# A delta-rule recurrence with two MLP-like stages on one core: six chunks in flight instead of four, and another order of work on every engine

**Trace summary.** One profiled execution on the slowest core, in us unless ns is written; L12 is line 12 of the kernel. 1 busy time (PEld: TensorE's weight loads), 2 busy tenths in 40 slices (PEclk: granted clock), 3 DMA queues, 4 the chain that ended last, 5 costly groups with the idle time before them and its releaser, 6 DMA issues.

```text
span 1055.9 us, 27611 instructions
## 1 busy us (share of the span) xinstructions
PE 895.9 (85%) x10771; PEld 831.3 (79%) x10771; DVE 687.3 (65%) x1057; ACT 516.8 (49%) x889; POOL 520.5 (49%) x440
## 2 busy tenths in 40 slices
PE   2687878777777878767989989898999999999998
PEld 1576767666666767657979979798999999999998
DVE  6799999899989999879692672925533333333331
ACT  3587878678777878755341331414422322322320
POOL 4778787778778787437461341614322222222210
PEclk9899999999999999999999999999999999999999
DMA  8011111121211123013102020024110110110000
GB/s 291 3 39 48 47 54 43 35 62 33 62 35 61 34 62 107 17 69 115 58 15 76 0 89 0 15 97 146 57 46 16 30 45 15 30 45 15 30 23 23
DMA packets 36908, 55.13 MB, mean 52 GB/s; under 512 B 6464, under 2 KB 33344, under 8 KB 36800
## 3 DMA queue, kind: packets, MB, share of 16 engines
q1 hardware_dynamic: 36800, 53.59, 15.7%
HBM read 39.42 MB, written 14.16 MB: 51 GB/s over the span
## 4 chain that ended last, share of the span: by engine, by line
PE 38%; issue 22%; DVE 18%; POOL 17%; ACT 3%; DMA 0%; POOLq 0%; DVEq 0%; SPq 0%; ACTq 0%
PE bank L829 11%; PE bank L831 11%; PE bank L830 11%; POOL alo L1769 5%; DVE r L1256 3%; POOL nat L1760 3%; POOL beta_mask L1744 3%; POOL ksq L1739 2%; POOL ub_t L1776 1%; DVE turns L1252 1%; POOL nat L1763 1%; DVE r L1254 1%; DVE turns L1250 1%; DVE z L1264 1%; DVE wfull L1051 1%
## 5 line engine op out<-in xcount | busy, mean ns | idle before, releaser
L1694 ACT ACTIVATE h_hi<-bank 128x384 fp32r<-128x384 f32 x96 | 47.3, 492 | 147.9 <-PE bank L831 147.9
L1769 POOL TENSOR_TENSOR alo<-wfull,ahi 128x512 f16<-128x512 f32 x96 | 111.4, 1164 | 8.3 <-ACT ahi L1433 7.6
L1067 DVE TENSOR_TENSOR zt<-bank,const 128x512 f16<-128x512 f32 x144 | 98.9, 687 | 23.3 <-PE bank L647 21.1
L1382 DVE SCALAR_TENSOR_TENSOR h_lo<-bank,h_hi 128x384 fp32r<-128x384 f32 x96 | 53.3, 557 | 93.2 <-ACT h_hi L1694 93.2
L1433 ACT ACTIVATE trit<-bank 128x512 f16<-128x512 f32 x144 | 85.6, 594 | 32.5 <-PE bank L676 29.1
L829 PE MATMUL bank<-wtok,z 128*128 128x384 f32 x288 | 97.9, 340 | 2.7 <-DVE z L1264 2.6
L829 PE MATMUL bank<-xn_hi,w_hi 128*128 128x384 f32 x288 | 96.4, 335 | 3.6 <-issue 2.5
L830 PE MATMUL bank<-wtok,z 128*128 128x384 f32 x288 | 97.0, 337 | 0.0
L831 PE MATMUL bank<-wtok,z 128*128 128x384 f32 x288 | 96.9, 337 | 0.0
L831 PE MATMUL bank<-h_hi,w_lo 128*128 128x384 f32 x288 | 96.3, 334 | 0.0
L829 PE MATMUL bank<-h_hi,w_hi 128*128 128x384 f32 x288 | 96.3, 334 | 0.0
(11 more groups left out here) (173 smaller groups left out, 2868.7 us busy)
## 6 DMA issues: line engine op xcount, KB each, us to landing
kq<-k_tokens SPq DMA_DIRECT2D x24, 192.0 KB, 2.5
kq<-q_tokens SPq DMA_DIRECT2D x24, 192.0 KB, 2.5
vall<-v_tokens SPq DMA_DIRECT2D x4, 1152.0 KB, 11.8
vraw<-v_tokens SPq DMA_DIRECT2D x24, 192.0 KB, 3.4
x_attention<-y_t SPq DMA_DIRECT2D x24, 192.0 KB, 1.9
xn<-x_attention SPq DMA_DIRECT2D x4, 1152.0 KB, 5.9
x_second<-ut SPq DMA_DIRECT2D x24, 192.0 KB, 1.9
x<-x_second SPq DMA_DIRECT2D x8, 576.0 KB, 4.2
```

The costliest lines, as they stand in the source:

```text
L1067: v.tensor_tensor(first_half(zt[lv], lv), compact(bank_z, lv), mask, ALU.mult).then_inc(z_sb, 1)
L1382: v.scalar_tensor_tensor(h_lo[:, f, :], banks[2 + f % 3][:, 0:TB], 0.0, h_hi[:, f, :].bitcast(F32), ALU.max, ALU.subtract).then_inc(hlo_ok, 1)
L1694: a_.activation(h_hi[:, f, :], banks[2 + f % 3][:, 0:TB], ACT.Relu).then_inc(hhi_ok, 1)
L1769: g_.tensor_tensor(alo[o % RING][part], wfull[u % 2][:, :, :], ahi[o % RING][part], ALU.subtract)\
```

**Old kernel.**

| | before |
|---|---|
| median of 3 runs | 1057.99 us |
| profiled execution | 1057.72 us, span 1055.9 us |
| TensorE matmul busy | 895.9 us (85%) |
| VectorE (DVE) busy | 687.3 us (65%) |
| ScalarE (ACT) busy | 516.8 us (49%) |
| GpSimd (POOL) busy | 520.5 us (49%) |
| chain that ended last | PE 38%, issue 22%, DVE 18%, POOL 17%, ACT 3% |

**Computes.**

```python
k_n = k / (np.linalg.norm(k, axis=-1, keepdims=True) + 1e-06)
state = np.zeros((B, H, D, D))
for t in range(S):                                   # S = 768
    y[:, :, t] = np.einsum('bhd,bhde->bhe', q[:, :, t], state)
    v_old = np.einsum('bhde,bhd->bhe', state, k_n[:, :, t])
    state = state + beta_t * np.einsum('bhd,bhe->bhde', k_n[:, :, t], v[:, :, t] - v_old)
# then, on x = y by token:
theta = x @ w_theta
u = x + w_tok_r @ (x * cos(theta)) + w_tok_i @ (x * sin(theta))
x = u + relu(u @ w_ch)
x = x + relu(layernorm(x) * g @ w_ch1) @ w_ch2
```

**Modification.** Slot g now solves chunk g+1, inverts chunk g+2, prepares chunk g+3, transposes and scales chunk g+4 and squares the keys of chunk g+5, while the outputs of chunk g are finished: six chunks are in work. Every engine gets a new order. The hardware loop is gone: all slots are written out, from g = -5 to 22. ScalarE writes the outputs out of PSUM (`y_out`, VectorE before) and GpSimd scales v (`scaled_v`, ScalarE before) and forms the low half of the state (`state_lo`, VectorE before). One scale of q holds for all heads of a token, so that the factor of the output is one number per token. The float16 parts of k and q lie in five fields of 64 columns per head, so that GpSimd's `natural_lo` is one instruction for three, and `tt1` writes even and odd columns apart. ScalarE evicts the transposed halves (`tt_evict`, `stack`) as before. The loads and the stages behind A change only where they join this; beta is loaded at once.

```diff
-        def slots(eng, emit, before=lambda g: None, between=lambda c: None):
...
+        def do(op, n, *args):
+            if 0 <= n < STEPS:
+                op(n // NCH, n % NCH, *args)
+
+        def solve(op, n, *args):
+
+            if n < LAST:
+                do(op, n, *args)
...
+        FIRST, LAST = -5, STEPS - 1
...
+            def emit(g):
+                solve(outputs, g)
+                do(level_z, g + 2, 0)
+                do(level_tt, g + 1, 5)
+                solve(from_state, g + 1, 0, bank_r[0])
+                do(level_t, g + 2, 0)
+                do(level_tt, g + 2, 0)
+                do(transpose_q, g + 3)
+                do(level_z, g + 2, 1)
+                do(transposes, g + 3, 1)
+                solve(from_state, g + 1, 2, bank_y)
+                solve(first_solution, g + 1)
+                do(level_t, g + 2, 1)
+                do(level_tt, g + 2, 1)
+                do(gram, g + 3, 0)
+                do(level_z, g + 2, 2)
+                solve(residual, g + 1)
+                do(level_t, g + 2, 2)
+                solve(correction, g + 1)
+                do(level_tt, g + 2, 2)
+                do(level_z, g + 2, 3)
+                do(gram, g + 3, 1)
+                do(level_t, g + 2, 3)
+                do(gram, g + 3, 2)
+                do(level_z, g + 2, 4)
+                do(level_tt, g + 2, 3)
+                solve(new_state, g + 1)
+                do(level_t, g + 2, 4)
+                do(level_tt, g + 2, 4)
+                do(gram, g + 3, 3)
+                do(t1_transpose, g + 3)
+                do(level_z, g + 2, 5)
+                do(transposes, g + 4, 0)
...
+            pe.wait_ge(consts16, 3)
+            for g in range(FIRST, LAST):
...
+            def largest_q(b, o):
+                wait(dve, ksq_ok, b, NCH, o + 1)
+                v.tensor_reduce(norms[o % NCH][:, 2 * H:2 * H + 1], kq[o % RING][:, 1, :], AX.X, ALU.max,
+                                apply_absolute_value=True).then_inc(maxq_ok, 1)
 
...
 
                 i = o % RING
+                even, odd = (x[:, :, :].rearrange("p h (k two) -> p h k two", two=2)[:, :, :, e] for x, e in
+                             ((trit[i], 0), (trit[i], 1)))
+                a_odd = ahi[i][:, 0, :, :].rearrange("p h (k two) -> p h k two", two=2)[:, :, :, 1]
+                ident_even, ident_odd = (ident16[:, e::2] for e in range(2))
                 wait(dve, ahi_ok, b, 4 * NCH, 4 * o + 2)
-                v.tensor_tensor(trit[i][:, :, :], ahi[i][:, 0, :, :], over_heads(tt1_mask16[:, :], H), ALU.mult)\
-                    .then_inc(tt1_ok, 1)
-                wait(dve, tt1_ok, b, 2 * NCH, 2 * o + 1)
-                v.tensor_tensor(trit[i][:, :, :], trit[i][:, :, :], over_heads(ident16[:, :], H), ALU.add)\
-                    .then_inc(tt1_ok, 1)
+                v.tensor_copy(even, over_heads(ident_even, H)).then_inc(tt1_ok, 1)
+                v.tensor_tensor(odd, a_odd, over_heads(tt1_mask16[:, 1::2], H), ALU.mult).then_inc(tt1_ok, 1)
+                wait(dve, tt1_ok, b, 3 * NCH, 3 * o + 2)
+                v.tensor_tensor(odd, odd, over_heads(ident_odd, H), ALU.add).then_inc(tt1_ok, 1)
 
...
+            def y_scale(b, c):
                 wait(dve, y_ok, b, NCH, c)
-                v.tensor_scalar(fy[:, :], norms[c % NCH][:, H:2 * H], vmax[:, 2:3], 2.0**-10, ALU.mult, ALU.mult)\
+                v.tensor_tensor(fy[:, :], norms[c % NCH][:, H:H + 1], vmax[:, 2:3], ALU.mult)\
...
+            def emit(g):
+                do(z_evict, g + 2, 0)
+                solve(right_side, g + 1)
+                do(t_evict, g + 2, 0)
+                do(largest_q, g + 4)
+                do(z_evict, g + 2, 1)
+                do(y_scale, g + 1)
+                do(t_evict, g + 2, 1)
+                do(norm, g + 4)
+                do(z_evict, g + 2, 2)
+                solve(residual_of, g + 1)
+                do(masked, g + 3, 0)
+                solve(solution, g + 1)
+                do(z_evict, g + 2, 3)
+                do(masked, g + 3, 1)
+                do(t_evict, g + 2, 3)
+                do(masked, g + 3, 2)
+                do(z_evict, g + 2, 4)
+                do(tt1, g + 3)
+                solve(state_sum, g + 1)
+                do(masked, g + 3, 3)
+                do(z_evict, g + 2, 5)
+                do(sums, g + 5)
...
             def natural_hi(b, o):
-                i = o % NCH
                 wait(act, knq_ok, b, NCH, o + 1)
-                cast(nat[i][:, 0:3:2, :, 0:D], knq[:, :, :, :], nat_hi)
-                cast(nat[i][:, 1, :, 64:64 + D], knq[:, 0, :, :], nat_hi)
+                cast(nat[o % NCH][:, :, :].rearrange("p h (five w) -> p h five w", five=5)[:, :, 0:4:3, 0:D],
+                     knq[:, :, :, :].rearrange("p a h d -> p h a d"), nat_hi)
+
+            def second_hi(b, o):
+                wait(act, knq_ok, b, NCH, o + 1)
+                cast(nat[o % NCH][:, :, P:P + D], knq[:, 0, :, :], nat_hi2)
 
...
+            def y_out(b, c):
+                wait(act, fy_ok, b, NCH, c + 1)
+                wait(act, y_mm, b, NCH, c + 1)
+                wait(act, y_st[c % 2], b, 16 * NCH // 2, 16 * (c // 2))
+                a_.activation(y_t[c % 2][:, :], bank_y[:, 0:HD], ACT.Copy, scale=fy[:, 0:1]).then_inc(y_ok, 1)
...
+            def emit(g):
+                do(t1, g + 2)
+                do(stack, g + 3, 0)
+                do(tt_evict, g + 1, 5)
+                solve(y_out, g)
+                solve(right_hi, g + 1)
+                do(tt_evict, g + 2, 0)
+                do(a_hi, g + 2, 3)
+                do(stack, g + 3, 1)
+                do(square_root, g + 4)
+                solve(u1, g + 1)
+                do(tt_evict, g + 2, 1)
+                do(stack, g + 3, 2)
+                do(t_evict, g + 2, 2)
+                do(a_hi, g + 3, 0)
+                do(tt_evict, g + 2, 2)
+                do(natural_hi, g + 4)
+                solve(ub_high, g + 1)
+                do(second_hi, g + 4)
+                do(a_hi, g + 3, 1)
+                do(tt_evict, g + 2, 3)
+                do(a_hi, g + 3, 2)
+                do(tt_evict, g + 2, 4)
+                do(t_evict, g + 2, 4)
+                solve(state_hi, g + 1)
 
...
-                i = o % NCH
-                wait(pool, nat_hi, b, 2 * NCH, 2 * o + 2)
-                for a in (0, 2):
-                    lo = g_.tensor_tensor(nat[i][:, a, :, 64:64 + D], knq[:, a // 2, :, :], nat[i][:, a, :, 0:D],
-                                          ALU.subtract)
-                lo.then_inc(nat_lo, 1)
-                g_.tensor_tensor(nat[i][:, 1, :, 0:D], knq[:, 0, :, :], nat[i][:, 0, :, 0:D], ALU.subtract)\
-                    .then_inc(nat_lo, 1)
+                wait(pool, nat_hi, b, NCH, o + 1)
+                parts = nat[o % NCH][:, :, :].rearrange("p h (five w) -> p h five w", five=5)
+                g_.tensor_tensor(parts[:, :, 1:5:3, 0:D], knq[:, :, :, :].rearrange("p a h d -> p h a d"),
+                                 parts[:, :, 0:4:3, 0:D], ALU.subtract).then_inc(nat_lo, 1)
+
+            def scaled_v(b, c):
+                wait(pool, v_ld[c % RING], b, 16 * (NCH // RING), 16 * (c // RING + 1))
+                if b == 0 and c == 0:
+                    pool.wait_ge(vscale, 3)
+                wait(pool, r_ok, b, NCH, c)
+                g_.tensor_tensor(vs_t[:, :], vraw[c % RING][:, :], vmax[:, 3:4].to_broadcast([P, HD]), ALU.mult)\
+                    .then_inc(vs_ok, 1)
+
+            def state_lo(b, c):
+                if c == NCH - 1:
+                    return
+                wait(pool, shi_ok, b, NCH - 1, c + 1)
+                wait(pool, s_ok, b, NCH - 1, c + 1)
+                g_.tensor_tensor(s_lo[0:64, :], state[0:64, :], s_hi[0:64, :], ALU.subtract).then_inc(slo_ok, 1)
 
...
+            def emit(g):
+                do(a_lo, g + 2, 2)
+                do(squares, g + 5)
+                do(beta_masks, g + 3)
+                if g > -2:
+                    do(scaled_v, g + 2)
+                do(a_lo, g + 2, 3)
+                do(scaled, g + 4)
+                solve(times_beta, g + 1)
+                do(a_lo, g + 3, 0)
+                solve(ub_low, g + 1)
+                do(a_lo, g + 3, 1)
+                do(natural_lo, g + 4)
+                solve(state_lo, g + 1)
```

More of the change, by code:

```diff
@@ L58, in delta_mix_mlp @@
     LEVELS = 6
+    K_PARTS = (0, 64)
+    Q_PARTS = 192
+    NAT = 320
     TB = HD
@@ L122, in delta_mix_mlp @@
         ident4096 = sba("ident4096", [P, P], F16)
-        beta = [sba(f"beta{i}", [P, H], F32) for i in range(NCH)]
-        norms = [sba(f"norms{i}", [P, 2 * H], F32) for i in range(NCH)]
-        fy = sba("fy", [P, H], F32)
+        beta = sba("beta", [P, STEPS, H], F32)
+        fy = sba("fy", [P, 1], F32)
         vmax = sba("vmax", [P, 8], F32)
@@ L132, in delta_mix_mlp @@
                 inverse_buffers(i)
-        nat = [sba(f"nat{i}", [P, 3, H, P], F16) for i in range(NCH)]
+        nat = [sba(f"nat{i}", [P, H, NAT], F16) for i in range(NCH)]
```

(200 more changed lines are left out.)

123 lines of the change are left out of this document (10 added, 113 removed).

**Estimate beforehand.** Stage A was taken as bound by VectorE; slots shortened to 15.8 us save 34 us, the loop's turn some 8 us, two light slots cost 4 us: 38 us in sum, 1020 us, between 1000 and 1045 us.

**After the run.** The kernel now needs 3.0% more time.

The changed kernel took 1090.03 us (median of four runs, 1088.03 to 1094.35) against 1058.74 us for the kernel before beside it (median of four), a ratio of 1.0298 with a 95% interval of 1.0260 to 1.0335. It is 3.0% slower; the forecast was 3.6% faster.

What follows compares the result with a forecast made beforehand.

Steps and rivals of the forecast that it cites:

- What bounds stage A is VectorE, 16.4 us of 17.5: Amid stage A: VectorE, busy 93.4 of 100 us, is the bound, with about 16.4 us in a slot of 17.5 us.
- The triangle gets perhaps 0.5 us shorter: VectorE's two passes over the triangle, one of which takes 1.29 us: the change takes perhaps 0.5 us from them.
- Most of the 1.2 us of the scale factor goes: VectorE's scale factor in each slot: the change takes away most of its 1.2 us.
- VectorE falls to 13.5 us a slot: VectorE's slot: less state's low half (1.0 us), write-out (about 0.5), most of the scale and some triangle, about 13.5 us remain.
- GpSimd stays near 14 us: GpSimd's slot: gains some 1.8 us (state's low half, scaling of v), gives back as much by one instruction for three.
- Four engines near 14 us give a slot of 15.8 us: Stage A's slot: four engines near 14 us, queues not filled fully, 15.8 us a slot; about 20 slots save 34 us.
- The loop's turn goes, some 8 us: Stage A's hardware loop: its turn, where TensorE waited 3.9 us for issue, disappears, saving some 8 us for the stage.
- Two light slots cost 4 us: Filling of the longer pipeline in stage A: two more, light slots cost 4 us.
- The way to a slower end that was named: State's chain: its low half waits behind GpSimd's other work; an 18.5 us slot would cost 20 us, near 1074 us.

**Why the prediction was wrong.**

**The main cause.** The change writes the triangle of the inverse with three strided VectorE instructions (every second column) instead of two over the whole tile, on the path that TensorE waits for in every slot. With the two passes put back and everything else as changed, the kernel took 1060.85 us instead of 1090.03; the kernel before took 1058.14 us beside it. So 29 of the 31 us of loss come by those three instructions, in the changed order of work; in the kernel before, the same three alone cost 14.4 us. They act in two ways. TensorE stands idle for about 2 us a chunk until the triangle is there, and in nine of the 22 slots before the last its granted clock fell to half for a while, which makes such a slot 18.8 to 19.8 us instead of 18.2. With matmuls that nobody uses put into that wait, the clock stayed at 1.00 and the kernel took 1079.55 us: 10.5 us by the clock. The other 18.7 us are gone only when the triangle is shorter, which makes the ordinary slot 0.5 us shorter at the same clock (17.7 against 18.2), brings the first solution 1.1 us earlier and makes what lies behind the last one 4.2 us shorter; why the last was not tested.

The miss is larger than that loss: 70 us lie between the forecast and the measured time, and 41 of them stay with the two-pass triangle. There, in the profiled executions, the slots gave 6.8 us where slot and loop were to give 42, the first solution came 10.0 us later where 4 were allowed, and what lies behind the last one gave 2.2.

**"What bounds stage A is VectorE, 16.4 us of 17.5."** Right as an account of busy time, wrong as an account of work. Busy time here holds waits: the passes over the triangle, the output's scale and the low half of the state, which read only SBUF, stand until GpSimd's instruction has ended, and count as busy meanwhile. As an estimate, each taken at its shortest in these traces (0.74, 0.69, 0.22 and 0.54 us against means of 1.24, 1.29, 1.17 and 1.02), 2.4 of the 16.4 us were such waits. In the changed kernel the multiplication took 2.15 us beside GpSimd's 1.83 us `nat`, and 0.73 us when `nat` was moved elsewhere.

**"The triangle gets perhaps 0.5 us shorter."** The wrong step that decided the outcome: it got 1.6 us longer (4.1 against 2.5). The strided multiplication and addition over 512 columns take 0.72 and 0.73 us at their shortest, as long as the dense ones over 1,024 (0.74 and 0.69); the strided copy takes 0.50. So three half passes are longer than two whole ones even when nothing holds them up (1.95 against 1.43 us), and there is one more instruction to meet GpSimd. The Trainium skill (VectorE: DVE Perf Modes, "What auto-detection actually checks") asks for 16-bit tensors with a step of one for the doubled rate of such an instruction; these durations agree.

**"Most of the 1.2 us of the scale factor goes."** It went from eight numbers per token to one and from 1.17 to 1.29 us, since all of it but the shortest (0.15 us) is a wait for GpSimd: it ended at 251.00 us, when GpSimd's instruction beside it ended at 250.99. In the kernel before with only the triangle changed, the old scale of eight numbers took 0.26 us, because its neighbours had moved.

**"VectorE falls to 13.5 us a slot."** It lost the state's low half (0.8 us averaged over the chunks) and the write-out (0.56), and gained 1.6 at the triangle and 0.1 at the scale: 16.4 − 1.4 + 1.7 = 16.7 us, which is what its slots show.

**"GpSimd stays near 14 us."** Right: 13.9. But one instruction of 1.8 us for three, the first two of which had taken 2.5 together, is also one longer stretch in which VectorE can be held up. With the two-pass triangle in the changed kernel, its second pass took 2.01 us, against 1.29 before.

**"Four engines near 14 us give a slot of 15.8 us."** This step lost the forecast 34 us, and not by the triangle alone. Even with the two-pass triangle the ordinary slot took 17.7 us, with VectorE busy for 16.2 of it; before it was 17.5. By the same estimate 3.0 of those 16.2 us were waits for GpSimd: work had left VectorE, and the waits had grown. What sets the slot at 17.7 us, and what the change could give with VectorE free of these waits, stays open: the run meant to show it, with the two-pass triangle and GpSimd's low parts of k and q moved behind the state's low half, made TensorE wait for those parts instead (25.1 us in 200) and took 1101.79 us.

**"The loop's turn goes, some 8 us."** Right: two slots of 21.6 and 21.4 us became ordinary ones, which by the slot of 17.5 us is 7.9 us.

**"Two light slots cost 4 us."** Too small. With the two-pass triangle the first solution still comes at 67.7 us, 10.0 later than before (57.7). It was not tested what of the longer filling costs this; it takes back all that the loop's turn gave.

**The way to a slower end that was named**, GpSimd on the state's chain by the low half of the state, was not it: in the changed kernel GpSimd stood idle until the state was there (2.43 us before that instruction in the slot from 234.64 us), and TensorE's waits from 200 to 400 us hold none for the low half of the state, where it had waited 11.6 us for it before.

**What to carry to other kernels.**

Before moving work off a busy VectorE, see how much of its busy time is work: set each SBUF-to-SBUF instruction beside GpSimd's timeline, and take the shortest duration of its kind as its price. Cutting a dense 16-bit pass into strided half passes saved nothing here, and merging GpSimd instructions made one longer stretch for VectorE to wait out. A wait that leaves TensorE idle can cost more than its length, because the matmuls behind it may run at the lower clock; the granted clock by slot shows it, and idle matmuls put into the wait show what it is worth.

**What the runs showed of the hardware that was not expected.**

- A VectorE instruction on a single column took 1.29 us on average and 0.15 us at its shortest. Of two in neighbouring slots, one took 1.02 and one 1.45 us, each ending within 0.02 us of a GpSimd instruction; the duration had little to do with its size.
- About 2 us of an idle TensorE were followed, in some slots and not in all, by about 3 us at half of the clock. The slot at 234.64 us (mean 0.91) and its neighbour at 253.78 us (1.00 throughout) had the same wait, 1.9 us; what sets them apart was not found. Work of no use in that wait made the whole kernel 10.5 us faster.
- Exchanging two neighbours in GpSimd's order, with no change of work, cost 28 us (1118.20 against 1090.03 us).
